# The low part of w1's last 64 rows: full-height matmuls in place of half-height pairs

## The chip, the cores and the metric

The kernel runs on one core of a Trainium2 chip. The metric is the device time of one execution in microseconds (us), as the median of several runs of the same program.

## The reference

Three stages follow each other: a short causal convolution over the sequence (7 taps, 8 heads), then two mixtures of experts. All have 14336 tokens of 192 numbers. The part that matters here is the expert:

```
h = relu(x[mask] @ w1[e])        # (tokens, 192) @ (192, 1024)
y = gate * (h @ w2[e])           # (tokens, 1024) @ (1024, 192)
```

Every token goes to one of 8 experts in each mixture. In the first mixture tokens with a skip score of 0 or less keep their value.

## The kernel before, in words

After the convolution and the routing of the first mixture, which fill the first 171 us, the kernel loops over tiles of 256 tokens that share an expert. The loop stands twice in the program: for `m == 0` (the first mixture, 33 tiles) and for `m == 1` (the second, 60 tiles). In the first mixture each tile also computes the routing of the second one for the tile before it (a transposition of its result, `transpose_y`, scores, ranks). The loops are hardware loops: every engine has its own, and at its end it branches back to its top.

The products are fp32 products put together from two reduced-precision terms: a number is split into a high part (rounded to the fp32r format) and a low part (the rest). So x is `xAh` and `xAl` for its first 128 features; `xB` holds the last 64 features twice, in partitions 0 to 63 their high part and in partitions 64 to 127 their low part. w1 is `w1h` and `w1l`, each with index 0 for the first 128 rows and index 1 for the last 64. With index 1 the 64 rows are stored twice, in partitions 0 to 63 and again in 64 to 127, because ScalarE and VectorE compute both parts from a `raw1` that was loaded twice. A full-height matmul of `w1h[1]` with `xB` is therefore the high part of w1 times both parts of x in one go.

What remains for the last 64 rows is the low part of w1. Before the change only its product with x's high part was computed (line 1086). For that a third copy of the high part exists, `xC`, in partitions 64 to 127, which ScalarE writes (line 561). Two matmuls of 64 partitions each, one on partitions 0 to 63 (`xB`) and one on 64 to 127 (`xC`), for two different banks, form a pair. A tile has 8 such matmuls, so 4 pairs, at the top of TensorE's loop; then 32 full-height matmuls of 256 columns (line 1095), 4 for each of 8 pieces of 128 of the hidden dimension, two pieces to a bank. Each bank gives `h_ready` when it is complete. ScalarE takes the relu and rounds (`hh`, line 607), VectorE computes the low part (`hl`, line 815), and TensorE multiplies both by w2, in 16 pairs of a matmul of 384 columns (line 1110) and one of 192 (line 1117) into banks 4 and 6.

For the next tile VectorE transposes x (lines 802, 803), ScalarE writes `xAh`, `xB` and `xC` (lines 559 to 561), and VectorE writes `xAl` and the lower half of `xB` (lines 808, 809), which gives `xT_ready`. TensorE waits for that at the top of its loop. The order of the work of each engine is written out by hand. In `m == 0` TensorE waits in the middle of the w1 matmuls (after the second bank) for `yrows_ready`, the result of the tile before (VectorE, lines 885 to 893), and transposes it (lines 1045, 1046).

Of the kernel before, what the change touches and what calls it, by code (L numbers as in the profile page):

```python
# [20 lines left out]
F32, F32R, BF16, I32 = mybir.dt.float32, mybir.dt.float32r, mybir.dt.bfloat16, mybir.dt.int32  # L21
# [9 lines left out]
def program(nc, x, weight_rev, w_skip, gate1, gate2, out_gate2, w1_all, w2_all, out):  # L31
# [14 lines left out]
    T = 256  # L46
    SUB = T // 128
    PAIRS = F // 256
# [17 lines left out]
    with ctx:  # L66
        def sb(name, shape, dt=F32):
            return ctx.enter_context(nc.sbuf_tensor(name, shape, dt))
# [4 lines left out]
        bank = [ctx.enter_context(nc.psum_tensor(f"bank{i}", [128, 512], F32)) for i in range(8)]  # L73
# [64 lines left out]
        w1h, w1l = (sb(n, [128, 2, 2, F], F32R) for n in ("w1h", "w1l"))  # L138
        w2 = sb("w2", [128, 2, FC, 2, D], F32R)
        xblocks = sb("xblocks", [128, 2, T])  # L140
        xT = sb("xT", [128, 2, T])
        xkeep = sb("xkeep", [128, SUB, ROW])
        xAh, xAl = (sb(n, [128, T], F32R) for n in ("xAh", "xAl"))
        xB, xC = (sb(n, [128, T], F32R) for n in ("xB", "xC"))
        hh, hl = (sb(n, [128, FC, T], F32R) for n in ("hh", "hl"))
        y_rows = sb("y_rows", [128, SUB, ROW])
        y_part = sb("y_part", [128, SUB, D])
# [341 lines left out]
        def _(act):  # L489
# [41 lines left out]
            with act.Fori(0, B) as b:  # L531
                for q in range(GPB):
                    n = b * GPB + q
# [13 lines left out]
                    for half in range(2):  # L547
                        used = HALVES[half] * QUAD
                        last = nc.scalar.copy(scoreT[0:used, half, :], SC[0:used, half, :])
# [4 lines left out]
            for m in range(2):  # L554
                s = mix_sems[m]
                def x_high(n):

                    act.wait_ge(s["x_trans"], n + 1)
                    nc.scalar.copy(xAh[:], xT[:, 0, :]).then_inc(s["x_high"], 1)  # L559
                    nc.scalar.copy(xB[0:64, :], xT[0:64, 1, :]).then_inc(s["x_high"], 1)  # L560
                    nc.scalar.copy(xC[64:128, :], xT[0:64, 1, :]).then_inc(s["x_high"], 1)  # L561

                def yT_copy(r):
                    act.wait_ge(s["yT_ready"], r + 1)
                    nc.scalar.copy(yT[:, 0, :], bank[5][:, 0:T]).then_inc(s["yT_copied"], 1)
                    nc.scalar.copy(yT[0:DB, 1, :], bank[5][0:DB, T:2 * T]).then_inc(s["yT_copied"], 1)

                def exp(r):
                    act.wait_ge(s["z"], r + 1)
                    nc.scalar.activation(escore[:, 0:SUB, 0:E + 1], score[:, 0:SUB, 0:E + 1],  # L570
                                         ACT.Exp).then_inc(s["e"], 1)

                def y_half(g):

                    act.wait_ge(s["keep_in"], g * 16 + 16)
                    act.wait_ge(s["y_ready"], g + 2)
                    for h in range(SUB):
                        nc.scalar.mul(y_part[:, h, :], bank[Y[h]][:, 0:D],  # L578
                                      xkeep[:, h, GATE:GATE + 1]).then_inc(s["y_part"], 1)

                x_high(0)
                act.wait_ge(tables_ready, m + 1)
                for e in range(SP_FILLS[m], E):
                    fill_bucket(act, m, e, filled)
                tiles = Tiles(act, m)
                with act.Fori(0, E // 2) as half:
                    for par in range(2):
                        e = half * 2 + par
                        first, end = tiles.of(e)
                        off = act.value_load(table[0:1, m, OFF, bass.ds(e, 1)], min_val=0, max_val=NB * CAP)  # L590
                        k = e + m * E

                        def piece(i):
                            high(k + 1, 1 - par, i)

                        pieces = Pieces(act, piece)
                        if m == 0 and par == 0:
                            pieces.none_if(half < 1)
                        if m == 1 and par == 1:
                            pieces.none_if(half > E // 2 - 2)  # L600
                        with act.Fori(first, end) as g:
                            act.wait_ge(s["y_ready"], g + 1)
                            if m == 0:
                                pieces.one()
                            for c in range(PAIRS):
                                act.wait_ge(s["h_ready"], g * PAIRS + (c + 1))
                                nc.scalar.activation(hh[:, 2 * c:2 * c + 2, :].rearrange("p c t -> p (c t)"),  # L607
                                                     bank[c][:], ACT.Relu).then_inc(s["h_high"], 1)
                                if c == 1:

                                    act.wait_ge(s["yrows_ready"], g + 1)
                                    act.dma_start(xkeep[:], tile_rows(g, off)
                                                  ).then_inc(s["keep_in"], 16)
                                    if m == 0:
                                        yT_copy(g)
                            x_high(g + 1)
                            if m == 0:
                                exp(g)
                            if m == 1:
                                y_half(g)  # L620
                            if m == 1:
                                pieces.one()
                        tiles.done(end)
                        pieces.rest()
                if m == 0:
                    n = last_tile(act, m)
                    yT_copy(n)
                    exp(n)
# [3 lines left out]
        def _(dve):  # L632
# [42 lines left out]
            for t in (routerA, routerB):  # L675
                c = slice(1 + 2 * E, 1 + 3 * E)
# [20 lines left out]
            with dve.Fori(0, B) as b:  # L697
                for q in range(GPB):
                    n = b * GPB + q
# [94 lines left out]
            for m in range(2):  # L794
                s = mix_sems[m]
# [8 lines left out]

                def x_low(n):

                    dve.wait_ge(s["x_high"], n * 3 + 3)
                    nc.vector.tensor_tensor(xAl[:], xT[:, 0, :], xAh[:].bitcast(F32), ALU.subtract)  # L808
                    nc.vector.tensor_tensor(xB[64:128, :], xT[0:64, 1, :], xB[0:64, :].bitcast(F32),  # L809
                                            ALU.subtract).then_inc(s["xT_ready"], 1)  # L810
# [126 lines left out]
                if m == 0:  # L937
                    n = last_tile(dve, m)
# [6 lines left out]
        def _(pe):  # L945
# [64 lines left out]
            with pe.Fori(0, B) as b:  # L1010
                for q in range(GPB):
                    n = b * GPB + q
                    pe.wait_ge(rows_ready, n + 1)
                    for half in range(2):
                        pe.wait_ge(tr_copied, n * 2 + (half + 1))
                        for i in range(HALVES[half]):
                            r = rows[0:W, q, half * HALVES[0] + i, :]
                            nc.tensor.transpose(bank[4][:, i * W:(i + 1) * W], r[:, 0:128], ident[0:W, 0:W])  # L1018
                            last = nc.tensor.transpose(bank[5][0:DB, i * W:(i + 1) * W], r[:, 128:D], ident[0:W, 0:W])  # L1019
# [5 lines left out]
                    for w, xT in ((routerA, x1A), (routerB, x1B)):  # L1025
                        for k in range(4):
                            used = 1 if k == 3 else 2
                            last = nc.tensor.matmul(SC[k * QUAD:(k + 1) * QUAD, 0:used, :], w[:],
                                                    xT[:, 0:used, k * W:(k + 1) * W],
                                                    start=(w is routerA), stop=(w is routerB), skip_group_check=True)  # L1030
# [7 lines left out]
            for m in range(2):  # L1038
                s = mix_sems[m]
# [31 lines left out]
                with pe.Fori(0, E // 2) as half:  # L1071
                    for par in range(2):
# [6 lines left out]
                        settle(pe)  # L1079
                        with pe.Fori(first, end) as g:  # L1080
                            pe.wait_ge(s["xT_ready"], g + 2)
                            for c in range(0, PAIRS, 2):
                                for u in range(2):
                                    for rows_at in range(2):
                                        k0, at = slice(rows_at * 64, rows_at * 64 + 64), 2 * (c + rows_at) + u
                                        nc.tensor.matmul(bank[c + rows_at][:, u * T:(u + 1) * T],  # L1086
                                                         w1l[k0, par, 1, at * 128:(at + 1) * 128], (xB, xC)[rows_at][k0, :],
                                                         start=(u == 0), stop=False, skip_group_check=True)
                            for c in range(PAIRS):
                                for u in range(2):  # L1090
                                    f = slice((2 * c + u) * 128, (2 * c + u + 1) * 128)
                                    o = bank[c][:, u * T:(u + 1) * T]
                                    terms = ((w1h, 0, xAh), (w1h, 0, xAl), (w1l, 0, xAh), (w1h, 1, xB))
                                    for i, (w, half_, xs) in enumerate(terms):
                                        last = nc.tensor.matmul(o, w[:, par, half_, f], xs[:], start=False,  # L1095
                                                                stop=(i == 3), skip_group_check=True)
                                last.then_inc(s["h_ready"], 1)
                                if m == 0 and c == 1:
                                    transpose_y(g)
# [3 lines left out]
                            for j in range(FC):  # L1103
                                if j % 2 == 0:
                                    pe.wait_ge(s["h_low"], g * PAIRS + (j // 2 + 1))
                                for h in range(SUB):
# [8 lines left out]
                                    if j == 0:  # L1115
                                        high_terms()
                                    last = nc.tensor.matmul(bank[Y[h]][:, 0:D], hl[:, j, t], w2[:, par, j, 0, :],  # L1117
                                                            start=False, stop=False)
# [6 lines left out]
                if m == 0:  # L1125
                    n = last_tile(pe, m)
# [30 lines left out]
```

## Time and profile before

| | |
|---|---|
| median of 3 runs | 1124.97 us (1124.86 to 1124.97) |
| profiled execution | 1125.92 us, its span from first to last instruction 1124.0 us |
| TensorE matmul | busy 1052.6 us (94%), 8478 instructions |
| TensorE weight load | busy 991.9 us (88%) |
| VectorE | busy 705.7 us (63%) |
| ScalarE | busy 528.2 us (47%) |
| GpSimd | busy 383.2 us (34%) |
| mean granted TensorE clock | 0.972 of full speed |
| line 1095 on the chain that ended last | 31.9% of the span |
| line 1086 on that chain | 5.5% |

Matmuls overlap each other, so the length of one says little: what one costs is the distance from its start to the start of the next. "PE" is TensorE's matmul and "PEld" its weight load, DVE is VectorE, ACT ScalarE, POOL GpSimd.

### The profile page before, as it was taken

How to read it: one execution, taken by the hardware profiler on the slowest of the kernel's cores; microseconds unless marked ns; L12 is line 12 of the kernel's file. 1: busy time of each engine (PE TensorE's matmuls, PEld its weight loads, DVE VectorE, ACT ScalarE, POOL GpSimd, SP SyncE). 2: the span in 40 equal slices, each digit the busy share in tenths (PEclk: the TensorE clock that was granted, in tenths of full speed). 3: DMA queues.
4: the chain of work that ended last, by engine and by line, in shares of the span. 5: the costliest groups of instructions: out<-in, count | busy, mean ns of one | idle time of the engine just before them, and what ended most of it. 6: DMA issues, size and time to landing. Idle time of an engine off the chain costs nothing.

```text
span 1124.0 us, 32029 instructions
## 1 busy us (share of the span) xinstructions
PE 1052.6 (94%) x8478; PEld 991.9 (88%) x8479; DVE 705.7 (63%) x2264; ACT 528.2 (47%) x1190; POOL 383.2 (34%) x420
## 2 busy tenths in 40 slices
PE   6888756999999999999699999999999999999997
PEld 6666645999999999999699999999999999999997
DVE  0555663787888888888745565555555556565554
ACT  1545531444444444545345455554545455454443
POOL 2577774233323333333313232222323223223212
PEclk8998986999999999999889999999999999999999
DMA  8654424433434344434253343433434334223332
GB/s 235 196 155 155 129 83 138 116 87 84 87 80 96 85 99 100 90 82 107 58 141 95 74 110 66 111 81 80 114 78 114 64 93 96 63 59 69 63 64 49
DMA packets 252850, 110.90 MB, mean 99 GB/s; under 512 B 170499, under 2 KB 247798, under 8 KB 252832
## 3 DMA queue, kind: packets, MB, share of 16 engines
q1 hardware_dynamic: 210856, 62.45, 26.3%
q0 software_dynamic: 14560, 27.96, 7.1%
q10 hardware_dynamic: 27416, 20.30, 6.6%
q14 instruction: 13, 0.11, 0.0%
q8 instruction: 5, 0.08, 0.0%
HBM read 79.48 MB, written 33.08 MB: 100 GB/s over the span
## 4 chain that ended last, share of the span: by engine, by line
PE 83%; issue 6%; POOL 4%; DVE 2%; DMA 2%; ACT 1%; ACTq 1%; POOLq 0%; SPq 0%; DVEq 0%
PE bank L1095 32%; PE bank L1110 26%; PE bank L1117 12%; PE bank L1086 5%; POOL buckets L432 4%; PE bank L1057 2%; PE bank L1056 1%; PE bank L955 1%; DMA buckets<-rows,slot_i 1%; PE bank L1045 1%; PE bank L1046 1%; ACT rows L519 1%; PE bank L1018 1%; PE bank L1019 0%; DMA toep_halo<-rev_w 0%
## 5 line engine op out<-in xcount | busy, mean ns | idle before, releaser
L1110 PE MATMUL bank<-w,hh 128*128 128x384 f32 x1488 | 444.3, 361 | 1.0 <-DVE hl L815 1.0
L1117 PE MATMUL bank<-w,hl 128*128 128x192 f32 x1488 | 363.8, 255 | 0.0
L815 DVE SCALAR_TENSOR_TENSOR hl<-bank,hh 128x512 fp32r<-128x512 f32 x372 | 252.6, 689 | 127.4 <-ACT hh L607 124.5
L607 ACT ACTIVATE hh<-bank 128x512 fp32r<-128x512 f32 x372 | 221.4, 598 | 161.5 <-PE bank L1095 155.5
L1117 PEld LDWEIGHTS bank<-w,hl 128*128 128x128 f32 x1488 | 282.8, 191 | 0.0
L1110 PEld LDWEIGHTS bank<-w,hh 128*128 128x128 f32 x1488 | 280.2, 188 | 2.1 <-DVE hl L815 1.2
L458 POOL DMA_INDIRECT out<-y_rows,out_i x120 | 117.3, 978 | 413.9 <-DVE out_i L893 382.6
L1095 PE MATMUL bank<-xAh,w1h 128*128 128x256 f32 x744 | 222.5, 299 | 0.0
L1095 PE MATMUL bank<-xAh,w1l 128*128 128x256 f32 x744 | 209.9, 282 | 0.0
L1095 PE MATMUL bank<-xB,w1h 128*128 128x256 f32 x744 | 208.7, 281 | 0.0
L1095 PE MATMUL bank<-xAl,w1h 128*128 128x256 f32 x744 | 208.1, 280 | 0.0
L1095 PEld LDWEIGHTS bank<-xAh,w1h 128*128 128x128 f32 x744 | 141.8, 191 | 12.8 <-issue 0.7
L1095 PEld LDWEIGHTS bank<-xAh,w1l 128*128 128x128 f32 x744 | 141.8, 191 | 0.0
L1095 PEld LDWEIGHTS bank<-xAl,w1h 128*128 128x128 f32 x744 | 141.3, 190 | 0.0
L1095 PEld LDWEIGHTS bank<-xB,w1h 128*128 128x128 f32 x744 | 140.7, 189 | 0.0
L432 POOL DMA_INDIRECT buckets<-rows,slot_i x112 | 111.7, 997 | 63.3 <-issue 32.9
L453 POOL DMA_INDIRECT buckets<-s_rows,slot_i x68 | 66.9, 984 | 174.9 <-DVE slot_i L872 151.6
L559 ACT CAST xAh<-xT 128x256 fp32r<-128x256 f32 x95 | 38.6, 407 | 162.1 <-DVE xT L803 162.1
L891 DVE SCALAR_TENSOR_TENSOR y_rows<-bank,xkeep,y_part 128x192 f32<-128x192 f32 x186 | 68.6, 411 | 33.3 <-ACT y_part L578 33.3
L808 DVE TENSOR_TENSOR xAl<-xT,xAh 128x256 fp32r<-128x256 f32 x95 | 40.4, 425 | 75.0 <-ACT xC L561 75.0
L578 ACT ACTIVATE y_part<-bank,xkeep 128x192 f32<-128x192 f32 x120 | 43.9, 417 | 88.3 <-PE bank L1110 88.3
L1086 PE MATMUL bank<-xB,w1l 64*128 64x256 f32 x372 | 69.7, 307 | 13.9 <-DVE xB L809 13.9
(157 smaller groups left out, 1377.5 us busy)
## 6 DMA issues: line engine op xcount, KB each, us to landing
xblocks<-buckets SPq DMA_DIRECT2D x570, 32.0 KB, 1.8
xkeep<-buckets ACTq DMA_DIRECT2D x93, 196.0 KB, 2.7
xwin<-x SPq DMA_DIRECT2D x17, 672.0 KB
raw<-w_all SPq DMA_DIRECT2D x56, 192.0 KB
raw<-w_all SPq DMA_DIRECT2D x56, 128.0 KB
raw<-w_all SPq DMA_DIRECT2D x112, 64.0 KB
out<-y_rows,out_i POOLq DMA_INDIRECT x120
buckets<-rows,slot_i POOLq DMA_INDIRECT x112
```

Of the source, the lines that this page charges most:

```text
L432: nc.gpsimd.indirect_dma_start(out=buckets, out_offset=bass.IndirectOffsetOnAxis(ap=slot_i[0:W, q % 2, t:t + 1], axis=0), in_=rows[0:W, q, ...
L453: nc.gpsimd.indirect_dma_start(out=buckets, out_offset=bass.IndirectOffsetOnAxis(ap=slot_i[:, 0, h:h + 1], axis=0), in_=s_rows[:, h, :], i ...
L458: nc.gpsimd.indirect_dma_start(out=out, out_offset=bass.IndirectOffsetOnAxis(ap=out_i[:, h:h + 1], axis=0), in_=y_rows[:, h, 0:D], in_offs ...
L578: nc.scalar.mul(y_part[:, h, :], bank[Y[h]][:, 0:D], xkeep[:, h, GATE:GATE + 1]).then_inc(s["y_part"], 1)
L607: nc.scalar.activation(hh[:, 2 * c:2 * c + 2, :].rearrange("p c t -> p (c t)"), bank[c][:], ACT.Relu).then_inc(s["h_high"], 1)
L808: nc.vector.tensor_tensor(xAl[:], xT[:, 0, :], xAh[:].bitcast(F32), ALU.subtract)
L815: nc.vector.scalar_tensor_tensor(hl[:, 2 * c:2 * c + 2, :].rearrange("p c t -> p (c t)"), bank[c][:], 0.0, h, ALU.max, ALU.subtract).then_ ...
L891: nc.vector.scalar_tensor_tensor(y_rows[:, h, 0:D], bank[Y[h]][:, D:2 * D], gated, y_part[:, h, :], ALU.mult, ALU.add)
L1086: nc.tensor.matmul(bank[c + rows_at][:, u * T:(u + 1) * T], w1l[k0, par, 1, at * 128:(at + 1) * 128], (xB, xC)[rows_at][k0, :], start=(u = ...
L1095: last = nc.tensor.matmul(o, w[:, par, half_, f], xs[:], start=False, stop=(i == 3), skip_group_check=True)
L1110: return nc.tensor.matmul(bank[Y[h]][:, 0:2 * D], hh[:, j, t], w2[:, par, j, :, :].rearrange("p a d -> p (a d)"), start=(j == 0), stop=(j ...
L1117: last = nc.tensor.matmul(bank[Y[h]][:, 0:D], hl[:, j, t], w2[:, par, j, 0, :], start=False, stop=False)
```

## The change

The 8 half-height matmuls are removed. Each of the 8 pieces gets a fifth full-height matmul of 256 columns instead, `w1l[1]` (both copies) with `xB` (high and low part). It computes the same product as before and, beyond it, the low part of w1 times the low part of x. `xC` and ScalarE's copy into it are gone, and the first full-height matmul of each piece now starts the accumulation.

```diff
-        xB, xC = (sb(n, [128, T], F32R) for n in ("xB", "xC"))
+        xB = sb("xB", [128, T], F32R)
...
-                    nc.scalar.copy(xC[64:128, :], xT[0:64, 1, :]).then_inc(s["x_high"], 1)
...
-                    dve.wait_ge(s["x_high"], n * 3 + 3)
+                    dve.wait_ge(s["x_high"], n * 2 + 2)
...
-                            for c in range(0, PAIRS, 2):
-                                for u in range(2):
-                                    for rows_at in range(2):
-                                        k0, at = slice(rows_at * 64, rows_at * 64 + 64), 2 * (c + rows_at) + u
-                                        nc.tensor.matmul(bank[c + rows_at][:, u * T:(u + 1) * T],
-                                                         w1l[k0, par, 1, at * 128:(at + 1) * 128], (xB, xC)[rows_at][k0, :],
-                                                         start=(u == 0), stop=False, skip_group_check=True)
                             for c in range(PAIRS):
                                 for u in range(2):
...
-                                    terms = ((w1h, 0, xAh), (w1h, 0, xAl), (w1l, 0, xAh), (w1h, 1, xB))
+                                    terms = ((w1h, 0, xAh), (w1h, 0, xAl), (w1l, 0, xAh), (w1h, 1, xB), (w1l, 1, xB))
                                     for i, (w, half_, xs) in enumerate(terms):
-                                        last = nc.tensor.matmul(o, w[:, par, half_, f], xs[:], start=False,
-                                                                stop=(i == 3), skip_group_check=True)
+                                        last = nc.tensor.matmul(o, w[:, par, half_, f], xs[:], start=(i == 0),
+                                                                stop=(i == 4))
```

## Rows read from the trace of the kernel before

**Rows 1.** Waits of TensorE, 171 to 1120 us: total us, times, longest

```profile
PE bank L1086 <- DVE xB L809: 13.9, 2, 8.3
...
PE bank L1110 <- DVE hl L815: 1.0, 1, 1.0
```

**Rows 2.** Two stretches: busy PE, PEld, DVE, ACT, POOL, then granted clock, DMA

```profile
200.00:545.00 345.00, 345.00 (x2706) 328.74 (x2704) 281.03 (x1052) 164.82 (x367) 109.77 (x122) 1.00 0.40 92
575.00:1117.00 542.00, 542.00 (x4250) 523.20 (x4249) 311.11 (x678) 275.44 (x587) 144.56 (x146) 1.00 0.36 83
```

**Rows 3.** Line 1086 over the span: what ended the idle time before it

```profile
  DVE xB L809: 28.3, 4
  issue: 16.9, 91
```

**Rows 4.** Timeline of a tile boundary, second mixture: start us, length, instruction

```profile
804.52 0.36 PE L1110 MATMUL bank<-w,hh 128*128 128x384 f32 x1
804.55 0.42 DVE L809 TENSOR_TENSOR xB<-xT,xB 64x256 fp32r<-64x256 f32 x1
804.72 0.25 PE L1117 MATMUL bank<-w,hl 128*128 128x192 f32 x1
...
805.10 0.36 PE L1110 MATMUL bank<-w,hh 128*128 128x384 f32 x1
805.38 0.18 PEld L1086 LDWEIGHTS bank<-xB,w1l 64*128 64x128 f32 x1 [0.18 <-issue]
...
805.60 0.28 PE L1086 MATMUL bank<-xB,w1l 64*128 64x256 f32 x1
...
806.05 0.38 PE L1095 MATMUL bank<-xAh,w1h 128*128 128x256 f32 x1
...
806.27 0.28 PE L1095 MATMUL bank<-xAl,w1h 128*128 128x256 f32 x1
...
809.89 0.34 PE L1110 MATMUL bank<-w,hh 128*128 128x384 f32 x1
...
810.07 0.25 PE L1117 MATMUL bank<-w,hl 128*128 128x192 f32 x1
```

**Rows 5.** Timeline around a tile boundary, first mixture

```profile
348.67 0.42 DVE L809 TENSOR_TENSOR xB<-xT,xB 64x256 fp32r<-64x256 f32 x1
...
350.12 0.36 PE L1110 MATMUL bank<-w,hh 128*128 128x384 f32 x1
...
350.41 0.38 PE L1086 MATMUL bank<-xB,w1l 64*128 64x256 f32 x1
...
352.08 0.41 DVE L893 COPY y_rows<-xkeep 128x2 f32<-128x2 f32 x1
...
353.06 0.27 PE L1045 MATMUL bank<-ident,y_rows 128*128 128x128 f32 x1
```

**Rows 6.** Timeline after the score matmuls, first mixture, inside a loop pass

```profile
356.24 0.39 PE L1057 MATMUL bank<-routerB,yT 64*128 64x16 f32 x2
356.56 0.44 PE L1110 MATMUL bank<-w,hh 128*128 128x384 f32 x1
356.84 0.25 PE L1117 MATMUL bank<-w,hl 128*128 128x192 f32 x1
```

**Rows 7.** Warm-up loop (line 972): stretch, PE busy (matmuls under way), clock, DMA

```profile
6.90:6.95 0.05, 0.05 (x5) 1.00 0.04 0
6.95:7.00 0.05, 0.05 (x4) 1.00 0.09 1
```

**Rows 8.** The copy into `xC`: ns min/median/max, first and last start

```profile
L561 ACT CAST xC<-xT x95: 402/404/407, 170.2 to 1116.0; 64x256 fp32r<-64x256 f32 x95
```

**Rows 9.** Timeline at the start of each mixture's loop, three engines

```profile
189.29 0.45 DVE L802 STREAM_TRANSPOSE xT<-xblocks 128x256 f32<-128x256 f32 x1 [9.33 <-DMA xblocks<-buckets]
...
569.58 0.60 ACT L607 ACTIVATE hh<-bank 128x512 fp32r<-128x512 f32 x1 [7.92 <-PE bank L1095]
...
570.96 0.44 PE L1110 MATMUL bank<-w,hh 128*128 128x384 f32 x1 [1.04 <-DVE hl L815]
```

## The prediction

> **What bounds the kernel now.** I read the page first (TensorE busy 94% of the span, its granted clock, the chain), then TensorE's waits, then busy times by stretch, then the timeline of single tiles. Busy time alone proves little here, since matmuls overlap. The waits settle it: over both mixtures' loops TensorE waited for another engine only a handful of times, 13.9 us in 2 places for `xB`, the longest 8.3, and 1.0 us once for `hl` [rows 1]. Between 200 and 545 us and between 575 and 1117 us it is busy without a gap at a granted clock of 1.00, its upper level of 2.4 GHz, while the other engines are far from full [rows 2]. So in both loops the distance between the starts of TensorE's instructions sets the time, and a tile costs what these distances add up to. The question is only how many ns of TensorE a tile gains or loses.
>
> **What the four pairs cost now.** Take the boundary at 805 us [rows 4]. The last matmul of the old tile (line 1110) starts at 805.10. The first pair starts at 805.38, 0.28 later. The second starts at 805.60, 0.22 later. The first full-height matmul starts at 806.05, so the block of four pairs takes 0.67 us, and the second full-height one at 806.27, again 0.22 later. From there 31 distances lead to the first line 1110 matmul at 809.89: 3.62 / 31 = 0.1168 us each. The whole way from the last line 1110 to the next is 809.89 − 805.10 = 4.79 us.
>
> The pairs are thus not only four slots of 0.117 us. Each change between half-height and full-height work costs something: inside a run of equal work a line 1110 matmul is followed after 804.72 − 804.52 = 0.20 us [rows 4], but before the pairs it is 0.28, and the weight load of the first pair starts together with its matmul instead of ahead of it, with a gap in the weight loads of 0.18 us before it. The same shows inside a loop pass, where no branch and no tile boundary can be the reason: the score matmuls of 64 partitions (line 1057) are followed by a full-height line 1110 after 0.32 us for two matmuls of 16 columns, and the next start is 0.28 us away and not 0.20 [rows 6]. The gap before the pairs occurs at 91 boundaries, 16.9 us in all, or 0.186 us each, and is put down to no releaser [rows 3]. It is alike in both mixtures (350.41 − 350.12 = 0.29 as 805.38 − 805.10 = 0.28), though `xB` was finished 805.38 − 804.97 = 0.41 us before the pairs in the one and 350.41 − 349.09 = 1.32 us in the other [rows 4, 5]. A late operand would not give a constant gap.
>
> **The change, part by part.** (1) The block of pairs goes: −0.67 us per tile. (2) Eight full-height matmuls come, in a run with the other 32: 8 × 0.1168 = +0.93 us. If nothing else moved, a tile would be longer by 0.26 us. (3) With the pairs the two changes of height at the loop's top go too. The last line 1110 matmul and the first line 1095 one then have the same height, so the first start is 0.20 us after line 1110 and not 0.28, and the next follows after 0.117 and not 0.22. Together: 0.20 + 40 × 0.1168 = 4.87 us where 4.79 stood, **+0.08 us per tile**. This third part is the one no row shows as such, since every loop top of the trace has pairs. Its bounds: 0.26 if the gap and the late weight load stay (they belong to the loop's end), and +0.06 if the first distance is 0.18, as between the first line 1110 and line 1117 [rows 4]. I take the low side, because the gap's twin is found inside a pass [rows 6], and because another loop shows how little a branch costs. The warm-up loop branches after every 8 matmuls; at its ends the number of matmuls under way falls from 5 to 4 and no lower [rows 7], so at most one start of some 0.06 us is missed there, and that loop has no long matmuls behind which a branch could hide.
>
> The Trainium skill ("TensorEngine Tiling (Array Packing)", Key Properties) says that changing the tiling mode, not merely the tile, drains TensorE; by that rule the gap leaves with the pairs and the sum is 0.08 per tile, and rows 6 agree with it in size. The same skill ("Runtime: NRT & Kernel Launch", Instruction fetch mechanics) says that a taken branch whose target lies outside the fetched pages stalls until they are fetched; by that one the gap would stay and a tile would cost 0.26 us more. The number of instructions in TensorE's loop is the same before and after, 8 removed and 8 added.
>
> (4) ScalarE loses one copy of 0.404 us per tile [rows 8], and VectorE's `xAl` and `xB` can come up to 0.40 us earlier. In the steady tiles nothing waits for them (above), so this is worth nothing there; it only lengthens the lead of `xB` from 0.41 us to about 0.8, which covers the 0.1 to 0.2 us by which TensorE now wants it sooner. If that cover were missing, it would cost those 0.2 us in 60 tiles. At the start of a mixture TensorE does wait for `xB`. In the first mixture the 0.4 us are lost again at once: the second tile's x arrives by DMA only at 189.29, after VectorE idled 9.33 us [rows 9], so neither a shorter start nor a longer first tile shows. In the second the first tile's w2 matmuls waited 1.04 us for `hl`, behind a relu that ScalarE began only at 569.58 [rows 9]. Up to that much of extra matmuls is hidden there, and the copy gone may give its 0.4 us. I count −0.4 us once, and no cost for the two first tiles.
>
> (5) In the first mixture TensorE reaches `transpose_y` sooner: 0.20 + 20 × 0.1168 = 2.54 us after the last line 1110 matmul, where it was 353.06 − 350.12 = 2.94. What it waits for, `y_rows`, was ready at 352.49, 2.37 us after [rows 5]. That lead of 0.17 us is thin but was one of the poorer cases, and VectorE's chain ahead of it gets shorter, since banks now complete 5 × 2 × 0.117 = 1.17 us apart and no longer 0.93, so a w1 piece between two of them delays it less. I take 0, and up to 0.1 us × 32 = 3 us as the bound.
> (6) The first bank completes earlier in the tile, the fourth as long before the w2 matmuls as before. h_high and h_low follow at 0.60 and 0.69 us a bank, well inside 1.17. No DMA is changed or moved.
>
> **The sum.** 91 tiles × 0.08 = +7.3, minus 0.4: **+6.9 us**. Against the profiled execution that is 1125.92 + 6.9 = 1132.8 us; the median of the runs shown is 0.95 us lower than it, so the forecast is 1124.97 + 6.9 = **1131.9 us**, 0.6% slower. What can be told from no change is 0.2%, some 2.3 us.
>
> **Rivals.** (B) *The gap belongs to the loop's end.* Then TensorE still starts 0.28 us after line 1110, with an unhidden weight load: 91 × 0.26 − 0.4 = +23.3, 1148.2 us. For it: every loop top of the trace has the gap. Against it: rows 6 and 7. A mixed case, where only the 0.08 before the first start stays, gives 0.16 per tile and 1139 us.
> (C) *Full-height matmuls run closer together once nothing interrupts them.* The change breaks even at (4.79 − 0.20) / 40 = 0.1148 us a matmul, only 2 ns under what was measured; each ns less is worth 40 × 91 = 3.6 us, and at 0.113 the kernel would be at 1118.5 us, faster than before. For it: the margin is small, and a fixed cost at the height changes could still leak into the distances that I averaged. Against it: the 31 distances are even to the 0.01 us of the timeline, far from any change of height, in tile after tile. The same side is reached if the clock is granted earlier at the two mixture starts, but that is worth a few us at most.
> (D) *The `transpose_y` lead is used up* in the first mixture: +3 us more, 1135, inside my range.
>
> **Chances.** Forecast, with (D), 0.74; mixed case 0.05; (B) 0.10; (C) or another gain that brings it to within 0.2% or beyond, 0.11. The forecast's own range is 1129.5 to 1135.5. For 8 in 10 it runs from 1128.5, a little of (C), to 1142, which holds the mixed case. Slower by over 0.2%: 0.89; within: 0.07; faster: 0.04.
>
> **What the new profile would show.** Right: 40 line 1095 matmuls in a run, 4.87 us from the last line 1110 to the next, weight loads without a gap at the loop's top, every steady tile longer by 0.08 us. Step 3 wrong: a start 0.28 us after line 1110 and a second one 0.22 later, tiles longer by 0.26. Step 4 wrong: TensorE waits for `xB` in steady tiles. Step 5 wrong: waits at line 1045 in many tiles. The prediction fails most likely through step 3, since all but 0.4 us of it stands on 0.08 us, a small difference of two large terms.

## The result and the profile after

The changed kernel takes 1131.72 us (median of 5 runs, 1129.42 to 1134.27), the kernel before 1124.97 us. The ratio is 1.0054, with a 95% interval of 1.0034 to 1.0074: slower by half a percent. The forecast was 1131.9 us. The profiled execution took 1129.42 us with a span of 1127.6 us.

The waits of TensorE over both loops (168 to 1125 us) are much what they were in [rows 1]: only the starts of the mixtures. Two waits of before that [rows 1] passes over come first, then those of the changed kernel:

```profile
PE bank L1063 <- DVE score L845: 9.6, 2, 8.1
PE bank L1045 <- DVE y_rows L893: 2.1, 1, 2.1
```

```profile
PE bank L1087 <- DVE xB L808: 13.3, 2, 8.2
PE bank L1062 <- DVE score L844: 9.4, 2, 7.9
PE bank L1044 <- DVE y_rows L892: 1.8, 1, 1.8
PE bank L1102 <- DVE hl L814: 1.6, 1, 1.6
```

Busy times in the two stretches of [rows 2] (columns as there):

```profile
200.00:545.00 345.00, 345.00 (x2692) 338.78 (x2691) 282.43 (x1050) 148.29 (x334) 107.32 (x121) 1.00 0.40 92
575.00:1117.00 542.00, 542.00 (x4226) 542.00 (x4224) 308.83 (x673) 247.53 (x526) 144.31 (x146) 1.00 0.37 83
```

TensorE is busy throughout as before. What is new is the second column: in the second mixture its weight loads now run without any gap, 542.00 of 542.00 us where it was 523.20. ScalarE (fourth column) does less, 247.5 instead of 275.4 us, and nothing gets faster by it.

The boundary between two tiles of the second mixture, to be held against [rows 4]. The old tile's last matmul of 384 columns (now line 1102) starts at 806.71:

```profile
806.71 0.36 PE L1102 MATMUL bank<-w,hh 128*128 128x384 f32 x1
806.74 0.19 PEld L1087 LDWEIGHTS bank<-xAh,w1h 128*128 128x128 f32 x1
806.91 0.28 PE L1087 MATMUL bank<-xAh,w1h 128*128 128x256 f32 x1
...
807.03 0.28 PE L1087 MATMUL bank<-xAl,w1h 128*128 128x256 f32 x1
...
811.46 0.28 PE L1087 MATMUL bank<-xB,w1l 128*128 128x256 f32 x1
811.58 0.34 PE L1102 MATMUL bank<-w,hh 128*128 128x384 f32 x1
```

The first load for the new tile is issued at 806.74, while the old matmul runs, and not 0.28 us after it. The first matmul starts 0.20 us after line 1102, the second 0.12 after that. The way to the next line 1102 is 811.58 − 806.71 = 4.87 us, as worked out.

Whole tiles measure the difference better than one boundary. The second and the last tile of the second mixture start here, 58 tiles apart; first the kernel before, then the changed one:

```profile
575.73 0.38 PE L1086 MATMUL bank<-xC,w1l 64*128 64x256 f32 x1
...
1108.54 0.38 PE L1086 MATMUL bank<-xB,w1l 64*128 64x256 f32 x1
```

```profile
575.74 0.28 PE L1087 MATMUL bank<-xAh,w1h 128*128 128x256 f32 x1
...
1112.05 0.28 PE L1087 MATMUL bank<-xAh,w1h 128*128 128x256 f32 x1
```

532.81 / 58 = 9.186 us and 536.31 / 58 = 9.247 us: **+0.060 us a tile**. The same count over 30 tiles of the first mixture gives 332.94 / 30 = 11.098 and 334.93 / 30 = 11.164, +0.066 us. Here the first distance counted is that from the third tile to the fourth. Over 91 tiles that is +5.6 us.

### The profile page after: what moved, and what is told of

Read it like the earlier page. It is cut to its first block, busy times and chain, and to the rows that moved or that the text cites. A ratio compares the mean times of both kernels' runs of the same rounds, so it can differ in the third digit from the quotient of the medians.

```text
span 1127.6 us, 31934 instructions
## 1 busy us (share of the span) xinstructions
PE 1058.1 (94%) x8478; PEld 1027.2 (91%) x8479; DVE 708.3 (63%) x2264; ACT 484.1 (43%) x1095; POOL 380.7 (34%) x420
## 4 chain that ended last, share of the span: by engine, by line
PE 84%; issue 6%; POOL 3%; DVE 2%; DMA 2%; ACT 1%; ACTq 1%; POOLq 0%; SPq 0%; DVEq 0%
PE bank L1087 38%; PE bank L1102 26%; PE bank L1109 12%; POOL buckets L432 3%; PE bank L1056 2%; PE bank L954 1%; PE bank L1055 1%; DMA buckets<-rows,slot_i 1%; ACT rows L519 1%; PE bank L1017 1%; PE bank L1044 1%; PE bank L1045 1%; PE bank L1018 1%; DMA toep_halo<-rev_w 0%; DMA rev_w<-kern_pad 0%
## 5 line engine op out<-in xcount | busy, mean ns | idle before, releaser
L1087 PE MATMUL bank<-xAh,w1h 128*128 128x256 f32 x744 | 212.7, 286 | 13.3 <-DVE xB L808 13.3
L1087 PE MATMUL bank<-xB,w1l 128*128 128x256 f32 x744 | 208.8, 281 | 0.0
L1087 PEld LDWEIGHTS bank<-xB,w1l 128*128 128x128 f32 x744 | 141.2, 190 | 0.0
```

## The experiments

"Tile" below is the distance between tile starts averaged as above, over 58 tiles of the second and 30 of the first mixture.

**Split the block of pairs in two.** The same matmuls as before the change, but the pairs of banks 2 and 3 stand ahead of bank 2:

```diff
-                            for c in range(0, PAIRS, 2):
-                                for u in range(2):
...
                             for c in range(PAIRS):
+                                if c % 2 == 0:
+                                    for u in range(2):
+                                        for rows_at in range(2):
...
```

> The kernel before with its block of four half-height pairs split in two: two pairs ahead of banks 0 and 1, two pairs ahead of banks 2 and 3. The same matmuls, two more changes of height per tile. Theory 'a change of height costs' (step 3 of the prediction): in the rows of before one block costs, beyond its four slots of 0.117 us, about 0.08 to enter, 0.10 for the first unhidden weight load, 0.09 to leave and 0.10 for the next unhidden load, 0.37 to 0.38 us in all; a second block adds that once more per tile, 91 x 0.38 = +34 us, so about 1159 us. Rival 'the gap belongs to the loop's end': the number of slots and of loop ends is unchanged, so 0 to +9 us, about 1125 to 1134.

Measured: 1162.66 us, ratio 1.0335 (1.032 to 1.035). The tile is 556.39 / 58 = 9.593 us, +0.407, and 345.44 / 30 = 11.515, +0.417. Two more changes of height cost 0.41 us with no matmul added. The second block stands far from the loop's end, and its timeline shows the same picture as the first:

```profile
810.28 0.28 PE L1096 MATMUL bank<-xB,w1h 128*128 128x256 f32 x1
810.49 0.39 PE L1087 MATMUL bank<-xB,w1l 64*128 64x256 f32 x1
...
810.72 0.28 PE L1087 MATMUL bank<-xB,w1l 64*128 64x256 f32 x1
810.92 0.39 PE L1096 MATMUL bank<-xAh,w1h 128*128 128x256 f32 x1
811.15 0.28 PE L1096 MATMUL bank<-xAl,w1h 128*128 128x256 f32 x1
```

Distances of 0.21, 0.23, 0.20 and 0.23 stand where 0.117 is the rule: together 0.40 us more. This block stands inside a loop pass, so rival (B), that the gap belongs to the loop's end, is out for these distances; for the loop's top itself the changed kernel shows it, with 0.20 us across the branch as inside a pass.

**No partner.** The kernel before with all eight half-height matmuls on partitions 0 to 63:

```diff
-                                        k0, at = slice(rows_at * 64, rows_at * 64 + 64), 2 * (c + rows_at) + u
+                                        k0, at = slice(0, 64), 2 * (c + rows_at) + u
-                                                         w1l[k0, par, 1, at * 128:(at + 1) * 128], (xB, xC)[rows_at][k0, :],
+                                                         w1l[k0, par, 1, at * 128:(at + 1) * 128], xB[k0, :],
```

> The kernel before with all eight half-height matmuls on partitions 0 to 63 (xB), so that none has a partner on the other half of the array. 'A change of height costs': the changes stay, and eight slots of 0.117 us stand where four did, +0.47 a tile, 91 x 0.47 = +43 us, about 1168, and 0.39 us a tile above the changed kernel, which has eight slots and no change of height. Rival 'pairs gain nothing in themselves' (a half-height matmul alone is as cheap as a pair's share): no change, about 1125.

Measured: 1172.34 us, ratio 1.0414 (1.0399 to 1.0429); tiles of 561.05 / 58 = 9.673 us, +0.487, and 347.19 / 30 = 11.573, +0.475. The block of eight in this kernel:

```profile
816.06 1.21 PE L1086 MATMUL bank<-xB,w1l 64*128 64x256 f32 x8
817.19 0.39 PE L1095 MATMUL bank<-xAh,w1h 128*128 128x256 f32 x1
```

The block takes 817.19 − 816.06 = 1.13 us where it was 0.67: 0.46 us for four more slots, so alone a half-height matmul of 256 columns costs what a full-height one costs, and only the partner makes it cheap. The pairs do give back four slots, 0.47 us, and their surroundings take about 0.41 of it. The difference is what the change lost. The 91 tiles explain +44 us and the whole run is +46.8: the distance from the second to the third tile of the first mixture is 14.40 us instead of 12.21, once, and why was not traced.

**No pairs.** The kernel before without the block. It leaves out the product of w1's low part with x, for w1's last 64 rows; `xC` is still written.

> The kernel before without its half-height pairs (the product of w1's low part with x's high part is left out for w1's last 64 rows); the copy into xC stays. 'A change of height costs': from line 1110 to the next line 1110 0.20 + 32 x 0.1168 = 3.94 us where 4.79 stood, -0.85 a tile, 91 x 0.85 = -77 us, 1048; in the first mixture TensorE then reaches transpose_y after 2.07 us, ahead of y_rows (2.11 us and later), which gives back 0.1 to 0.3 us a tile, so 1048 to 1058. 'Loop end': 0.28 + 0.22 + 31 x 0.1168 = 4.12, -0.67 a tile, -61 us, 1064 or more.

Measured: 1075.65 us, ratio 0.9553 (0.9539 to 0.9567). The theory's 1048 to 1058 missed it; the time lies where the rival had put it, at "1064 or more", and it is the tiles that speak against the rival. The shortest tiles of the second mixture are 8.31 us, 0.87 below the 9.186 of before, which is the −0.85 of the theory and not the rival's −0.67; but the mean is 491.24 / 58 = 8.470 us, and in the first mixture 328.21 / 30 = 10.940, only 0.16 below before. TensorE has become fast enough to wait. In the first mixture between 200 and 545 us:

```profile
PE bank L1045 <- DVE y_rows L893: 14.1, 21, 0.9
```

The mean tile is 10.940 − (11.098 − 0.87) = 0.71 us longer than it would be without waits, where the expectation allowed 0.3. Most of it is the `transpose_y` lead of the prediction's step 5, here really used up: the transposition starts on average 2.47 us after the tile does, and the 16 matmuls ahead of it take 16 × 0.117 = 1.87. In the second mixture some tiles lose 0.1 us and more at the loop's top:

```profile
645.48 0.42 DVE L809 TENSOR_TENSOR xB<-xT,xB 64x256 fp32r<-64x256 f32 x1
...
645.64 0.36 PE L1103 MATMUL bank<-w,hh 128*128 128x384 f32 x1
645.95 0.19 PEld L1088 LDWEIGHTS bank<-xAh,w1h 128*128 128x128 f32 x1 [0.21 <-DVE xB L809]
645.95 0.39 PE L1088 MATMUL bank<-xAh,w1h 128*128 128x256 f32 x1
...
646.18 0.28 PE L1088 MATMUL bank<-xAl,w1h 128*128 128x256 f32 x1
```

There is no change of height here, and yet the distances are 0.31 and 0.23 with the load unhidden. A late operand looks almost like a change of height. What tells them apart is when the operand was ready: 0.05 us before the load here (`xB` was done at 645.48 + 0.42 = 645.90), 0.41 us before it in [rows 4].

**No pairs, no copy.** The same kernel, with `xC` and its copy gone as well (edit as in the change).

> The kernel without its pairs (the same product left out as there) and now without the copy into xC too, so that VectorE writes xB 0.40 us sooner. In the run without pairs a second-mixture tile took 8.31 to 8.9 us, 8.47 on average, and where it was long xB had been ready only 0.05 us before TensorE's first load. Theory 'the copy's lead is what ran out' (step 4's cover): every such tile at 8.32, 58 x 0.15 = -9 us, 1067; the first mixture, where y_rows is late, as before. Rival 'the long tiles come from w1 and w2 pieces or from DMA': no gain, 1075.

Measured: 1076.46 us, ratio 0.9575 (0.9555 to 0.9594), the interval overlapping that of the run with the copy. My theory falls in the main. At the loop's top all is as it said: in the second mixture every tile now starts 0.20 us after the last w2 matmul. But the tile is 489.15 / 58 = 8.434 us and not 8.32. Of the 58 tiles 23 take 8.31 or 8.32 us. The rest of the loss stands further down, about half of it in the 28 tiles with a w1 piece, which take 8.42 to 8.46:

```profile
645.27 0.52 ACT L495 CAST w<-raw  x1
645.56 0.69 DVE L685 TENSOR_TENSOR w1l<-raw,w1h  x1 [2.05 <-ACT w1h L494]
...
646.17 0.73 DVE L890 SCALAR_TENSOR_TENSOR y_rows<-bank,xkeep,y_part 128x192 f32<-128x192 f32 x2
646.82 0.16 DVE L892 CAST out_i<-xkeep 128x2 int32<-128x2 f32 x1
646.89 1.28 DVE L814 SCALAR_TENSOR_TENSOR hl<-bank,hh 128x512 fp32r<-128x512 f32 x2
...
647.63 0.45 PE L1102 MATMUL bank<-w,hh 128*128 128x384 f32 x1
```

VectorE takes the weight piece (0.69 us) and the old tile's result first, so the first `hl` is done about 647.57 (half of the 1.28 us pair of line 814), and TensorE's first w2 matmul starts at 647.63. The other half is in seven tiles without a piece, one at each change of expert, which take 8.68 to 8.89 us. One of them starts at 626.74:

```profile
629.37 0.60 ACT L606 ACTIVATE hh<-bank 128x512 fp32r<-128x512 f32 x1 [1.64 <-PE bank L1087]
...
630.36 0.28 PE L1087 MATMUL bank<-xB,w1h 128*128 128x256 f32 x1
630.75 0.44 PE L1102 MATMUL bank<-w,hh 128*128 128x384 f32 x1
```

ScalarE's first relu comes 2.63 us after the tile's start, where it is 1.13 in the short tiles, and the first w2 matmul is 0.39 us after the last w1 one. So the rival named in the expectation, the w1 pieces, holds for half of the loss, and the change of expert, which neither had named, for the other.

**The copy kept.** The changed kernel with ScalarE's copy into `xC` and VectorE's wait for it left in.

> The changed kernel with ScalarE's copy into xC kept, unused, and awaited by VectorE as before. Prediction, step 4: the copy is worth nothing in steady tiles and 0.4 us once, at the start of the second mixture, so +0.4 us to the changed kernel, about 1130 to 1132. Rival 'TensorE wants xB sooner now and the copy's removal pays for that': xB comes 0.40 us later, its lead of 0.41 us less the 0.1 to 0.2 us by which the first weight load moved up is just about used, and up to 0.1 us is lost in 60 tiles, +6 us, about 1137.

Measured: 1131.61 us, ratio 1.0057 (1.0043 to 1.0071), and tiles of 9.247 us in the second mixture, the same as without the copy. In steady tiles the copy is worth nothing. At the tile boundaries of the second mixture `xB` is ready 0.58 us before TensorE's first weight load in the changed kernel (median) and still 0.15 us before it here. The changed kernel itself ran again:

> The changed kernel once more. Its tile is 0.06 us longer by its trace, 91 x 0.06 = +5.6 us, less what the starts give, 0.4 us by the prediction: +5 us, 1130; the first result was +6.8 with single runs from +4.4 to +9.3, and if that surplus is a spread of the parts outside the steady tiles, this one lies between +3 and +8.

Measured: 1131.10 us (6 runs, 1129.19 to 1132.26), ratio 1.0044 (1.0032 to 1.0056), tiles of 9.247 and 11.169 us. Whether the copy gives 0.4 us once cannot be told: the two medians differ by 0.5 us, and single runs of one program by 3.

**The scores at full height.** A price on height changes says where else they are paid. In the first mixture the score matmuls alternate between 128 and 64 partitions. With `yT`'s upper half and `routerB`'s upper rows zero, they can all be of full height:

```diff
-                        last = nc.tensor.matmul(LG2[:, h, :], yT[0:DB, 1, t], routerB[0:DB, 1 + E:NR],
+                        last = nc.tensor.matmul(LG2[:, h, :], yT[:, 1, t], routerB[:, 1 + E:NR],
...
-            for t, v in ((ident[:], 0.0),
+            for t, v in ((yT[:, 1, :], 0.0), (ident[:], 0.0),
```

On the kernel before and on the changed one:

> The kernel before with the score matmuls at full height, as above. Two changes of height per tile remain, around the pairs. 'A change of height costs': up to -0.75 us a tile, and transpose_y still comes 2.94 us after the last line 1110 matmul, where y_rows at 2.11 + 0.7 = 2.8 us is just in time: -20 to -25 us, 1100 to 1105 us. Rival: no gain, 1125.

> The changed kernel with the second half of the score matmuls (line 1057 of before) at full height: yT's upper 64 partitions are zero from the start and routerB's rows there are zero. No change of height is left in either loop. 'A change of height costs': the scores take 356.56 - 355.37 = 1.19 us for eight matmuls of 16 columns with four changes of height; without them some 0.5 us, and the next distance falls from 0.28 to 0.20, so up to -0.75 a tile in 34 tiles, -25 us. But transpose_y now comes 2.54 us after the last line 1110 matmul and VectorE's chain, which is tied to the w1 matmuls, comes up to 0.7 us later against it, so y_rows is late by 0.2 to 0.4 us: -10 to -18 us against the changed kernel, 1114 to 1122. Rival 'the scores cost what eight matmuls cost': no gain, 1131.

Measured: 1118.98 us on the kernel before, ratio 0.9951 (0.9934 to 0.9968), and 1129.06 us on the changed one, 1.0036 (1.0025 to 1.0047). The times in both expectations were missed: −5.8 us came on the kernel before, where −20 to −25 were expected. On the changed kernel the run times alone show no gain, since its own interval, 1.0032 to 1.0056, overlaps this one; its first-mixture tile does fall, from 11.164 to 332.63 / 30 = 11.088 us. On the kernel before:

```profile
350.29 0.29 PE L1056 MATMUL bank<-routerA,yT 128*128 128x16 f32 x2
350.43 0.37 PE L1057 MATMUL bank<-routerB,yT 128*128 128x16 f32 x2
350.65 0.37 PE L1056 MATMUL bank<-routerA,yT 128*128 128x16 f32 x2
350.88 0.37 PE L1057 MATMUL bank<-routerB,yT 128*128 128x16 f32 x2
351.10 0.42 PE L1110 MATMUL bank<-w,hh 128*128 128x384 f32 x1
351.36 0.25 PE L1117 MATMUL bank<-w,hl 128*128 128x192 f32 x1
```

351.10 − 350.29 = 0.81 us, against the 1.19 of before: the four changes of height were worth 0.38 us, about 0.1 each, and eight matmuls of 16 columns take 0.8 us by themselves and not the 0.5 that I had put. That is half of the 0.20 us that a change costs around the pairs. The next distance, 351.36 − 351.10 = 0.26 us, says where the other half is: it was 0.28 in [rows 6], so behind these short matmuls a weight load is late whether the height changes or not.

The shortest first-mixture tile of the kernel before falls by 0.41 us, to 10.69, the mean only to 326.16 / 30 = 10.872. In 13 of the 30 tiles `transpose_y` starts up to 0.2 us late, and in 10 the rank matmuls (line 1063) that wait for VectorE's score come up to 0.35 us late. On the changed kernel, 200 to 545 us, `transpose_y` takes more of it:

```profile
PE bank L1044 <- DVE y_rows L892: 4.9, 14, 0.4
```

**And `transpose_y` one bank later.** Both again, with the transposition and ScalarE's copies of it behind the third bank:

```diff
-                                if m == 0 and c == 1:
+                                if m == 0 and c == 2:
                                     transpose_y(g)
```

> The changed kernel with full-height scores, and transpose_y with its copy moved behind the third bank instead of the second (1.17 us later), so that y_rows is no longer late. Theory 'what the full-height scores saved was eaten by the wait for y_rows': the shortest first-mixture tile of the run before, 10.76 us, becomes the rule where 11.09 was the mean, -0.33 x 31 = -10 us against it, 1119. Rival 'the scores then wait for ScalarE's copy of yT' (two copies of 0.37 us behind a relu of 0.60): up to +0.3 us a tile, no gain, 1129.

> The kernel before with full-height scores and the same later transpose_y. First-mixture tiles of 10.69 us instead of 10.87 on average: -0.18 x 31 = -6 us, 1113, below every kernel so far. Rival: with banks only 0.93 us apart the scores wait for the copy of yT, and it stays at 1119 or gets worse.

Measured: 1119.72 us on the changed kernel, ratio 0.9955 (0.9941 to 0.9969), and **1115.92 us** on the kernel before, 0.9923 (0.9903 to 0.9943), the fastest full kernel of the study. The changed one did what was expected: its first-mixture tile is 323.60 / 30 = 10.787 us where it was 332.63 / 30 = 11.088, and `y_rows` stands only once more among the waits. On the kernel before the tile is 324.00 / 30 = 10.800 us, nearly every one alike, 0.07 below the 10.872 of the run before and not at the 10.69 of its shortest tiles. The trace shows where the 0.11 us go:

```profile
209.76 0.37 ACT L566 COPY yT<-bank 64x256 f32<-64x256 f32 x1
...
210.18 0.30 PEld L1056 LDWEIGHTS bank<-routerA,yT 128*128 128x128 f32 x2
210.19 0.39 PE L1056 MATMUL bank<-routerA,yT 128*128 128x16 f32 x2
```

The scores' first weight load comes 0.05 us after ScalarE's second copy of `yT` (done at 210.13) and together with its matmul, not ahead of it, and the scores take 0.91 us in all 30 tiles instead of 0.81. This is the rival of the expectation, the scores waiting for the copy; it holds, and costs 0.1 us a tile.

## Why the prediction was right

**Steps 1 and 2** (0.67 us away, 8 × 0.1168 us in) held: 40 starts from 806.91 to 811.58 are 4.67 us, 0.1168 each.

**Step 3**, on which nearly all stood, held. The gap and the unhidden load went with the pairs, and the split block shows that the change of height makes them, wherever it stands: 0.20 us for each change, half before the first matmul of the new height and half after it. The Trainium skill ("TensorEngine Tiling (Array Packing)", Key Properties) says that changing the tiling mode drains TensorE. The traces agree that there is a cost and that it lies at the change; whether a drain is what makes it they do not show. The Trainium skill ("TensorEngine Tiling (Array Packing)", Theoretical Speedup) gives up to twice the speed where a dimension is at most 64. That holds for the matmuls here, where two take one slot, and not for the block: four slots saved, 0.47 us, for 0.41 us of changes.

Of the evidence for step 3 one half was misread. The scores are followed by a distance of 0.28 us [rows 6], and I took that for the mark of a change of height; with all scores at full height it is still 0.26. Of the 0.32 us for two matmuls of 16 columns 0.22 stay as well. What [rows 6] had of the change was 0.10 us a time. The warm-up loop speaks for step 3 more strongly than I read it: in the trace its matmuls start 0.055 to 0.056 us apart from 5.4 to 8.3 us, across its ends too, and the count of 5 or 4 under way is only how many a stretch of 0.05 us touches.

**The size** of the term was a little off: +0.08 us a tile was predicted, 0.060 and 0.066 measured. Averaged over all 59 boundaries of the second mixture, the way from line 1110 to line 1110 was 4.800 us and is 4.863, where I had read 4.79 from one boundary and worked out 4.87: two errors of about 0.01 us make a quarter of so small a difference. The steady tiles therefore explain +5.6 us and not +7.3. That the median came out at +6.75 us, next to the forecast of +6.9, is partly luck; the second series has 1131.1 against 1125.6, +5.5. In single traces the parts outside the steady tiles move by 1.5 us from run to run: the first loop starts at 170.27 us in the trace of the first series and at 171.77 us in that of the second, for the same program.

**Step 4** held in that the steady tiles lose nothing, but its cover was not needed. I had put the price of doing without it at 0.2 us in 60 tiles; with the copy kept the tile is 9.247 us all the same, and a lead of 0.15 us is left. The lead without the copy is 0.58 us and not 0.8. Only with 0.87 us less of TensorE's work a tile, and the copy in place, was the lead of `xB` gone. My −0.4 us for one start, and the claim that DMA takes back the other, are below what these runs can tell.

**Step 5** cost nothing in the changed kernel: one wait for `y_rows`, at the transition between the mixtures, as before, so rival (D) did not come either. **Rival (C)**, a closer spacing in a longer run, did not come: 0.1168 before and after.

## What to carry to other kernels

Two half-height matmuls side by side take one slot, but each block of such pairs pays about 0.4 us here for entering and leaving. Four pairs of 256 columns (0.47 us saved) barely earn that; three (3 × 0.117 = 0.35) would lose by this estimate, which no run tests. Here it paid to enter the half height once a tile and not twice, and to pad the short score matmuls with zeros to full height. A small difference of large terms should be read from many tiles, not from one boundary. And before a gain on the bounding engine is multiplied by the number of tiles, ask which engines have less lead than the gain: without the pairs only 50 of 77 us arrived.

## What the runs showed of the hardware

A wait that ends 0.05 us before the first load and a change of height leave almost the same marks, distances of 0.31 and 0.23 us against 0.28 and 0.22, and weight loads that start with their matmul. Eight fp32 matmuls of only 16 columns (not rounded to fp32r) take 0.81 us, 0.10 each, each nearly as much as one of 256 columns in fp32r (0.117). A change of height costs 0.20 us among matmuls whose weight loads are hidden, and 0.10 us among the short ones, whose loads are not. A half-height matmul of 256 columns without a partner takes a full slot: four more slots cost 0.46 us. A loop's branch behind a long matmul costs nothing that the trace shows: 0.20 us from the last matmul of a pass to the first of the next.
